# One loop for the capacity search and the second layer's experts: expert q runs in iteration q + 2, its weight low parts and row lists made on VectorE between the steps of the search

### Which function is being tuned?

```python
# first layer: attention over local windows and block summaries, then for each expert e (argmax of gate + bias)
h = np.maximum(x[mask] @ w1[e], 0.0)               # 512 -> 1024
out[mask] = gate_w[mask, None] * (h @ w2[e])       # 1024 -> 512
# second layer
N, D = x.shape                                     # 3072, 512
cap = N // E                                       # 384
logits = x @ w_gate
order = np.argsort(-logits.flatten())
for idx in order:
    tok, e = (int(idx) // E, int(idx) % E)
    if assigned[tok] >= 0 or counts[e] >= cap:
        continue
    assigned[tok] = e
    counts[e] += 1
for e in range(E):
    mask = assigned == e
    h = np.maximum(x[mask] @ w1[e], 0.0)
    out[mask] = h @ w2[e]
```

### What was edited?

- The search and the second layer become one loop of 10 iterations, written out (no hardware loop). Iteration ph does phase ph of the search (ph up to 6), prepares expert r = ph - 1 (row list, gathered rows, weights) and computes expert q = ph - 2. Experts come in the order in which the search closes them.
- On TensorE an iteration is cut into 28 segments of the expert (16 of the hidden values, 12 of the output), and the matmuls of the search stand between them.
- Hidden values are computed transposed, for all 384 rows of an expert at once: 96 matmuls of 384 columns, and no transposes of the hidden values. The outputs are 72 matmuls of 512 columns. There are 12 transposes of rows for an expert.
- Each expert's rows are ranked and listed in its own iteration by a 0/1 tile of 128 x 24 x 128 on VectorE, so the slot table of all rows goes.
- Weights land in the buffer of their low parts, which VectorE then overwrites in place. It takes them (8 units of 1024 columns) between the steps of the search.
- The loads of the first layer's guessed weights are issued ahead of the last store of attention's rows.

The diff at its core (each name of a stage is followed by what it runs):

```diff
+LOWS_AT = [[], [], [], [0, 1], [2], [3], [4], [5]]
...
+        w1_at = sl("w1_landed", [P, 2, KC, F])
+        sl("below_w2", [P, 2 * KC * F])
+        w2_at = sl("w2_landed", [P, 2, FC, DM])
...
+        w1h, w1l = (sb(name, [P, 2, KC, F], F32R) for name in ("w1_high", "w1_low"))
+        w2h, w2l = (sb(name, [P, 2, FC, DM], F32R) for name in ("w2_high", "w2_low"))
...
+            for raw_, src in zip(raw, (w1, w2)):
+                sp.dma_start(raw_[:, :, :], src[0, :, :].rearrange("(c p) f -> p c f", p=P)).then_inc(guess_loaded, 16)
             sp.wait_ge(x_ready, B)
             store_x(B - 1, HP - 1)
...
-            with sp.Fori(0, E - 1) as kk:
-                load_weights(1, Index(kk, 1), Index(kk, 1))
+
+            def load_second(r):
+                sp.wait_ge(eid_ready, r + 1)
+                e = sp.value_load(eids[0:1, r:r + 1], min_val=0, max_val=E - 1)
+                if r >= 2:
+                    sp.wait_ge(hidden_done, FC * (r - 1))
+                sp.dma_start(w1_at[:, r % 2, :, :], w1b[bass.ds(e, 1), :, :].rearrange("o (c p) f -> p (o c) f", p=P)).then_inc(w1_in[r % 2], 16)
+                if r >= 2:
+                    sp.wait_ge(out_done, GT * (r - 1))
+                sp.dma_start(w2_at[:, r % 2, :, :], w2b[bass.ds(e, 1), :, :].rearrange("o (c p) f -> p (o c) f", p=P)).then_inc(w2_in[r % 2], 16)
+
+            for r in range(E):
+                load_second(r)
...
+            def gather_second(r, t):
+                pool.wait_ge(list_ready, r + 1)
+                if r:
+                    pool.wait_ge(rows_turned, GT * (r - 1) + t + 1)
+                col = GT * r + t
+                pool.indirect_dma_start(out=xg2[t][:, :], out_offset=None, in_=y_d[0:N, :],
+                                        in_offset=bass.IndirectOffsetOnAxis(ap=idx2[:, col:col + 1], axis=0)).then_inc(rows_in[t], 16)
+
+            def store_second(q, t):
+                pool.wait_ge(out_copied, GT * q + t + 1)
+                col = GT * q + t
+                pool.indirect_dma_start(out=out[:, :], out_offset=bass.IndirectOffsetOnAxis(ap=idx2[:, col:col + 1], axis=0),
+                                        in_=y2[t][:, :], in_offset=None).then_inc(out_stored[t], 16)
+
+            for ph in range(1, E + 2):
+                q, r = ph - 2, ph - 1
+                if r < E:
+                    for t in range(GT):
+                        gather_second(r, t)
+                if q >= 0:
+                    for t in range(GT):
+                        store_second(q, t)
+            for t in range(GT):
+                pool.wait_ge(out_stored[t], 16 * E)
...
+            def count(ph, t):
+                for j in range(TC):
+                    if j % (TC // 2) == 0:
+                        pe.wait_ge(ge_ready, 2 * STEPS * ph + 2 * t + 1 + j // (TC // 2))
+                    last = mm(bank[7][0:E, 0:KSEARCH], cb[:, j, :], ge[:, j, :], start=j == 0, stop=j == TC - 1)
+                last.then_inc(counted, 1)
+
+            def any_full(ph, t):
+                pe.wait_ge(full_ready, STEPS * ph + t + 1)
+                mm(bank[6][:, 0:KSEARCH], onesb[0:E, :], full[:, :], start=True, stop=True).then_inc(any_done, 1)
...
+            def rank_mine(r):
+                pe.wait_ge(mine_ready, r + 1)
+                mm(bank[5][:, RANK0:RANK0 + TC], tri[:, :], mineb[:, :], start=True, stop=True)
+                mm(bank[5][:, RANK0 + TC:RANK0 + 2 * TC], onesb[:, :], mineb[:, :], start=True, stop=True).then_inc(ranked, 1)
+
+            def list_mine(r):
+                pe.wait_ge(picks_ready, r + 1)
+                for j in range(TC):
+                    last = mm(bank[5][:, SLOT0:SLOT0 + 2 * GT], slot_hot[:, j, :], msel[:, j, :, :].rearrange("p a t -> p (a t)"),
+                              start=j == 0, stop=j == TC - 1)
+                last.then_inc(listed, 1)
+
+            def hidden(q, fc, half):
+                if fc == 0 and half == 0:
+                    pe.wait_ge(xlow_done, GT * (q + 1))
+                    pe.wait_ge(low_done, (W1U + W2U) * q + W1U)
+                if half == 0 and FC * q + fc >= 2:
+                    pe.wait_ge(hlow_done, FC * q + fc - 1)
+                f = slice(P * fc, P * fc + P)
+                for c in range(KC // 2 * half, KC // 2 * half + KC // 2):
+                    for t, (w, a) in enumerate(((w1h, xh2), (w1h, xl2), (w1l, xh2))):
+                        last = mm(bank[fc % 2][:, 0:CAP], w[:, q % 2, c, f], a[:, c, :], start=c == 0 and t == 0, stop=c == KC - 1 and t == 2)
+                if half:
+                    last.then_inc(hidden_done, 1)
+
+            def outward(q, t, part):
+                if part == 0:
+                    if t == 0:
+                        pe.wait_ge(low_done, (W1U + W2U) * (q + 1))
+                    if GT * q + t >= 2:
+                        pe.wait_ge(out_copied, GT * q + t - 1)
+                if t == 0:
+                    pe.wait_ge(hlow_done, FC * q + 2 * part + 2)
+                rows = slice(P * t, P * t + P)
+                for c in range(2 * part, 2 * part + 2):
+                    for n, (a, w) in enumerate(((hh2, w2h), (hh2, w2l), (hl2, w2h))):
+                        last = mm(bank[2 + t % 2][:, :], a[:, c, rows], w[:, q % 2, c, :], start=c == 0 and n == 0, stop=c == FC - 1 and n == 2)
+                if part == 3:
+                    last.then_inc(out_done, 1)
+
+            def turn_rows(r, t):
+                pe.wait_ge(rows_in[t], 16 * (r + 1))
+                pe.wait_ge(xlow_done, GT * r + t)
+                for c in range(KC):
+                    last = tr(bank[4][:, P * c:P * c + P], xg2[t][:, P * c:P * c + P], ident[:, :])
+                last.then_inc(rows_turned, 1)
+
+            for ph in range(E + 2):
+                q, r = ph - 2, ph - 1
+
+                def segment(k):
+                    if k < UPS:
+                        if q >= 0:
+                            hidden(q, k // 2, k % 2)
+                    else:
+                        t, part = (k - UPS) // 4, (k - UPS) % 4
+                        if q >= 0:
+                            outward(q, t, part)
+                        if part == 3 and 0 <= r < E:
+                            turn_rows(r, t)
+
+                for t in range(STEPS):
+                    if t == RANKS_AT and 0 <= r < E:
+                        rank_mine(r)
+                    if t == LIST_AT and 0 <= r < E:
+                        list_mine(r)
+                    if ph < PH:
+                        count(ph, t)
+                    segment(3 * t)
+                    if ph < PH:
+                        any_full(ph, t)
+                    segment(3 * t + 1)
+                    segment(3 * t + 2)
+                if ph < PH:
+                    count_found(ph)
+                segment(SEG - 4)
+                if ph < PH:
+                    spread_rows(ph)
+                segment(SEG - 3)
+                if ph < PH:
+                    rank_ties(ph)
+                segment(SEG - 2)
+                if ph < PH:
+                    count_taken(ph)
+                segment(SEG - 1)
...
+            def hidden_high(q, fc):
+                act.wait_ge(hidden_done, FC * q + fc + 1)
+                nc.scalar.activation(hh2[:, fc, :], bank[fc % 2][:, 0:CAP], ACT.Relu).then_inc(hhigh_done, 1)
+
+            def high_parts(r, units):
+                for u in units:
+                    if u == 0:
+                        act.wait_ge(w1_in[r % 2], 16 * (r // 2 + 1))
+                    if u == W1U:
+                        act.wait_ge(w2_in[r % 2], 16 * (r // 2 + 1))
+                    if u < W1U:
+                        ins = copy(w1h[:, r % 2, u, :], w1_at[:, r % 2, u, :])
+                    else:
+                        c = 2 * (u - W1U)
+                        ins = copy(*(w[:, r % 2, c:c + 2, :].rearrange("p c f -> p (c f)") for w in (w2h, w2_at)))
+                    ins.then_inc(high_done, 1)
+
+            def rows_high(r, t):
+                act.wait_ge(rows_turned, GT * r + t + 1)
+                copy(xh2[:, :, P * t:P * t + P], bank[4][:, :].rearrange("p (c t) -> p c t", c=KC)).then_inc(xhigh_done, 1)
+
+            def copy_out(q, t):
+                act.wait_ge(out_done, GT * q + t + 1)
+                if q:
+                    act.wait_ge(out_stored[t], 16 * q)
+                copy(y2[t][:, :], bank[2 + t % 2][:, :]).then_inc(out_copied, 1)
+
+            for ph in range(E + 2):
+                q, r = ph - 2, ph - 1
+                for fc in range(FC):
+                    if q >= 0:
+                        hidden_high(q, fc)
+                    if fc % 2 and 0 <= r < E:
+                        high_parts(r, [fc // 2])
+                if 0 <= r < E:
+                    high_parts(r, range(W1U, W1U + 2))
+                for t in range(GT):
+                    if q >= 0:
+                        copy_out(q, t)
+                    if 0 <= r < E:
+                        rows_high(r, t)
```

(163 more changed lines are left out.)

290 lines of the change are left out of this document (103 added, 187 removed).

### What did one profiled run look like?

How to read it: one execution, slowest core, us unless ns; L and a number is a source line. 1 busy time by engine, 2 the same in 40 slices (tenths; PEclk the granted TensorE clock), 3 DMA queues, 4 the chain that set the end, 5 groups by cost and what they waited for, 6 DMA issues and landing times.

```text
span 1198.1 us, 23541 instructions
## 1 busy us (share of the span) xinstructions
PE 925.9 (77%) x7460; PEld 761.5 (64%) x7461; DVE 569.3 (48%) x1602; ACT 324.3 (27%) x659; POOL 228.3 (19%) x339
## 2 busy tenths in 40 slices
PE   5999999258999999999943332222269999999995
PEld 4787787246888888888832222222158888888883
DVE  5766657663222222222236677777734444445431
ACT  2555445052222222222230000000023443434420
POOL 5643332011111211112110000000012222222220
PEclk9999999569999999999975555555579999999998
DMA  9668673444111111111111000000023543445300
GB/s 186 132 129 169 122 150 67 154 167 168 36 35 35 44 44 35 35 35 35 44 27 67 0 0 0 0 0 0 0 97 115 185 164 125 147 152 184 114 30 24
DMA packets 45988, 97.48 MB, mean 81 GB/s; under 512 B 7248, under 2 KB 19584, under 8 KB 45952
## 3 DMA queue, kind: packets, MB, share of 16 engines
q1 hardware_dynamic: 27200, 59.55, 17.2%
q0 software_dynamic: 8064, 26.46, 6.7%
q10 hardware_dynamic: 10688, 11.01, 4.6%
HBM read 77.49 MB, written 19.51 MB: 81 GB/s over the span
## 4 chain that ended last, share of the span: by engine, by line
PE 62%; issue 26%; DVE 6%; POOL 2%; DMA 2%; ACT 1%; DVEq 0%; ACTq 0%; SPq 0%; POOLq 0%
PE bank L688 43%; PE bank L600 3%; PE bank L712 3%; PE bank L581 3%; PE bank L641 2%; PE bank L695 2%; PE bank L735 2%; PE bank L618 2%; PE bank L590 1%; DMA q_eye<-in_q 1%; PE bank L728 1%; PE bank L632 1%; DVE ksum L1016 1%; ACT W L896 1%; DVE W L1210 1%
## 5 line engine op out<-in xcount | busy, mean ns | idle before, releaser
L688 PE MATMUL bank<-W,xh 128*128 (+1 forms) x784 | 253.8, 405 | 13.4 <-DVE gates L1216 10.6
L688 PE MATMUL bank<-W,hh 128*128 (+1 forms) x784 | 253.0, 404 | 11.6 <-DVE hl L1223 11.6
L688 PEld LDWEIGHTS bank<-W,xh 128*128 128x128 f32 x784 | 145.7, 191 | 45.9 <-issue 11.2
L688 PEld LDWEIGHTS bank<-W,hh 128*128 128x128 f32 x784 | 145.8, 191 | 44.0 <-issue 10.3
L688 PE MATMUL bank<-W,hl 128*128 (+1 forms) x392 | 156.4, 399 | 0.0
L688 PE MATMUL bank<-W,xl 128*128 (+1 forms) x392 | 155.9, 398 | 0.0
L779 PE MATMUL bank<-ge,cb 128*8 128x16 bf16 x1344 | 42.3, 172 | 106.6 <-DVE ge L1335 106.6
L1223 DVE TENSOR_TENSOR hl<-bank,hh 128x512 fp32r<-128x512 f32 x98 | 63.1, 686 | 96.9 <-ACT hh L896 91.5
L779 PEld LDWEIGHTS bank<-ge,cb 128*8 128x8 bf16 x1344 | 36.1, 83 | 111.9 <-DVE ge L1335 111.9
L896 ACT ACTIVATE xh<-bank 128x512 fp32r<-128x512 f32 x50 | 29.8, 595 | 268.5 <-PE bank L695 268.5
L520 POOL COPY sidx<-idx 128x1 int32 (+1 forms) x49 | 27.3, 556 | 368.4 <-DVE y L1231 249.2
(11 more groups left out here) (238 smaller groups left out, 1322.8 us busy)
## 6 DMA issues: line engine op xcount, KB each, us to landing
raw_w<-in_moe_w SPq DMA_DIRECT2D x20, 2048.0 KB, 9.4
va<-in_v_win SPq DMA_DIRECT2D x16, 585.0 KB, 6.3
k_raw<-in_k SPq DMA_DIRECT2D x16, 384.0 KB, 9.4
q_eye<-in_q ACTq DMA_DIRECT2D x16, 384.0 KB, 7.2
x_rows<-x ACTq DMA_DIRECT2D x12, 384.0 KB, 9.1
x_rows<-x SPq DMA_DIRECT2D x4, 387.0 KB, 7.2
xg<-x_rows,gidx POOLq DMA_INDIRECT x26, 3.4
y_rows<-y,sidx POOLq DMA_INDIRECT x25
```

Of the source, the lines that this page charges most:

```text
L688: last = mm(ps, lhs[a][:, c, :], rhs[b](c), start=c == 0 and t == 0, stop=c == n - 1 and t == 2)
```

### What were the times without the change?

| | |
|---|---|
| median of 3 runs | 1201.26 us (1201.22 to 1201.65) |
| the profiled execution: time, span | 1199.88 us, 1198.1 us |
| TensorE matmul, busy | 925.9 us, 77% of the span |
| TensorE weight load, busy | 761.5 us, 64% |
| VectorE, busy | 569.3 us, 48% |
| ScalarE, busy | 324.3 us, 27% |
| GpSimd, busy | 228.3 us, 19% |
| DMA | 97.48 MB, mean 81 GB/s |

### What happened to the run time?

Change in run time: -2.5%.

The changed kernel takes 1172.09 us (median of 4 runs, 1170.11 to 1173.87) against 1201.45 us for the kernel before, measured beside it; the ratio is 0.975, 95% interval 0.9729 to 0.9772. It is faster by 29 us, less than half of the 65 us that were forecast. Its profiled execution spans 1171.0 us.

The account below looks back on a forecast made before the run. Bound: VectorE, the fuller engine in shared iterations, with round trips and its phase-end chain. Iterations of 32, about 52, five times 60, three times 36, plus 5 us: 497 for 561, so 1201 becomes 1136 us, range 1085 to 1195.

Parts of the forecast that it names:

- a shared iteration of search and expert: Iterations 2 to 6 of the loop: search and expert overlap, neither hiding the other wholly, 60 us each, five times.
- 44 us of work: TensorE in a shared iteration: 34 us for the expert plus 10 us for the search.
- round trips and to VectorE's chain at the end of a phase: Shared iteration: each search step stays a round trip and a phase ends in a VectorE chain, so 60 us were taken.
- the way to the other side: Shared iterations: TensorE, often waiting, gets only half clock; some 80 us each, about 1236 us in all; slower 0.10.
- the 48 us forecast: VectorE's work in a shared iteration: search 22.5 us, low parts, and an estimated 9 us for the row list.
- a phase of the search with preparation: Iteration 1, search and expert preparation without expert matmuls: about 52 us.
- 34 us for an expert: Second layer on TensorE: an expert loses 24 transposes of 0.13 us and comes to some 34 us.
- The end after the last matmul: End of the kernel: 5 us for the last store.
- the old stretch: Kernel before, search and second layer with slot table and fill, from about 637 us to the end: 561 us.
- Iterations 0 and 1: Start of the loop, to the first expert: 32 us and about 52 us, 84 us forecast.
- the three experts without search: Last three iterations of the loop, expert work alone: 36 us each, 108 us forecast.
- The matmuls of 384 columns: Hidden matmuls on TensorE: an expert takes 36 us, not 34, if they wait for weight loads of 188 ns.

Follow-up runs that it names:

- the last two steps of ordering: On the uneven spread: low part of hidden chunk 3 ahead of step 2's marks, 1125.6 us; then two next-expert segments ahead of the first count, row turns and copies earlier, 1114.6 us.
- The uneven spread of segments: Expert segments spread unevenly over the search steps, four while VectorE makes the 0/1 tile, against the kernel with later close and earlier up-weight copies: 1132.1 us.

### Why was the prediction wrong in size?

The direction was right, and so was its reason, that the experts' work hides in the search. But the change gained 29 us where 65 had been forecast (1136 us, range 1085 to 1195, measured 1172.1). The time lay within the range; the size was off by more than half.

**The main cause: a shared iteration of search and expert costs 67 us, not 60.** Five of them took 334.5 us where 300 had been taken, and these 34.5 us are nearly all of the 35 that are missing. The iteration that was taken apart is made of three terms: 46.9 us of TensorE work at full clock, 13.6 us in which TensorE waits, almost all of it for VectorE, and 6.7 us because it works at half clock after its pauses. The forecast had 44 us of work and left 16 us to round trips and to VectorE's chain at the end of a phase. The work was 3 us larger and the waits 2 us smaller; the third term was missing. That iteration had the mildest clock of the five: over all of them the mean is 54.1 us busy and 12.8 us idle.

**The step that failed is the 60 us of a shared iteration, which put the half clock at nothing.** Half clock stood in the prediction only as the way to the other side: either none, or the whole of each shared iteration at half clock and 1236 us. What happened lies between: a granted clock of 0.82 to 0.90 over an iteration, and in the one taken apart 0.53 to 0.66 for 4 to 7 us after each of three pauses of 3 to 4.5 us. With small matmuls added in those pauses the clock was 1.00, and the same expert and search matmuls took 46.9 us in place of 53.6; the kernel got 9.9 us faster for doing more. A second run agrees: with search and expert apart, the same matmuls took 47.0 us; there the expert's ran at a clock of 0.98 to 1.00 and only the small ones of the search at 0.52. The Trainium skill, TensorE: Matmul & The Clock Gate, section "HAM oscillation — how this bites in real kernels", describes a loop whose every pass starts cold after a wait for a DMA. This trace agrees, with waits for VectorE in the DMA's place.

**The waits were real and belonged to named places, not to VectorE's load.** VectorE was busy 45 us of 67, near the 48 us forecast, so over an iteration it was never full. It stood between TensorE and the next step of the search in three places:
- At the head, 4.5 us. With the last weight and row low parts moved behind the next phase's preparation alone, the kernel took 1161.5 us.
- In step 5, 2.9 us. ScalarE copied a unit of weights only behind the last hidden chunk, VectorE waited for it ahead of its marks, and TensorE for the marks. With ScalarE copying each unit one chunk earlier alone, the kernel took 1145.2 us: 26.9 us for a wait of 2.9 in each of five iterations, since the half clock went with it (waits 3.3 us and busy time 2.2 us less an iteration).
- In step 2, 3.2 us, behind the 0/1 tile of 3.35 us. Cutting the tile in three made it worse (1181.3 us). Giving TensorE four segments meanwhile did nothing until the low part it needed next was moved too (from 1132.1 to 1125.6 us, and from 503.8 to 493.8 us from the search to the end).

The first two edits together give iterations of 60.0 us and 1132.1 us. That is the forecast's number and not its terms: 51.5 us busy at a clock of 0.91, and 8.2 us of waits, half of the 16 that it had left.

**What interleaving hides was taken too high.** The forecast had 52 us for a phase of the search with preparation and 34 us for an expert, 86 us in a row, and 60 us together: 26 us hidden in each shared iteration. With search and expert apart in these iterations one took 79 us and the kernel 1225.8 us, so 12 us are hidden, and interleaving brings 53.7 us. It has to pay for the preparation first, which lengthens a phase of the search from 32.0 to 47.4 us.

**Smaller terms.** The end after the last matmul takes 12.4 us and had been set at 5; it was 13.2 us before too, so it moves nothing. That was 7.4 us too little for the new loop, and the old stretch, taken as 561 us and really 569.2, was too short by 8.2 us; the two cancel. So these two misses fell out of the sum by luck. Iterations 0 and 1 took 82.8 us (84 forecast), the three experts without search 110.5 (108).

**The matmuls of 384 columns do not wait for weight loads.** The forecast left this open at 2 us an expert. At 256 columns they take 0.12 us each in place of 0.174, so the loads, 0.19 us each in the trace, do not set the pace even where they last longer than the step from one matmul to the next. The Trainium skill, TensorE: Matmul & The Clock Gate, section "Step-by-step: what each phase is for", says that weight loads are pulled ahead of matmuls in flight when the row groups do not conflict or the load goes to the background weight buffer. These runs agree in that loads of full 128x128 weights start while the matmul before is under way.

**Loading the first guess earlier was worth nothing:** put back, it gave 1172.8 us.

Open: moving the low part regained 2.6 us an iteration of the 4 expected, and the last two steps of ordering left the clock at 0.91 to 0.94. Within the shared iterations the pauses left are of 2 us or less, and which of them still let it fall was not tested. Length alone does not decide it: with the low part moved, the clock of one iteration fell for 3.4 us after 20 us at full clock in which no pause was over 0.45 us and TensorE was busy 18.4 us.

### What carries over to other kernels?

Where two chains are interleaved on one engine, list for each step what every other engine does between the two hand-overs, and in which order: a copy that stood one place too late on ScalarE, which was idle three quarters of the time, cost 5.4 us an iteration here. Price a pause of TensorE at more than its length, because the clock of the work behind it can halve: in the iteration taken apart, 10.6 us of pauses of 3 to 4.5 us brought 6.7 us of half clock, and in two others a pause of 0.6 us was followed by half clock as well. Look at the granted clock right behind each pause rather than at its mean. Compare edits over the stretch that they touch: the stages ahead of it moved by up to 10 us between executions here, more than some edits were worth. Before splitting a long operation in pieces, check that the steps which take the pieces have room; here moving TensorE's own work beside it helped, with everything that work needs.

### What did the runs show that was not expected?

- Useless matmuls in the pauses made the kernel faster: 1162.2 us against 1172.1, with 13.5 us more TensorE work in each of five iterations.
- The uneven spread of segments changed nothing (1132.1 us both) while one low part of 0.56 us stood a step too late; moving it gave 6.5 us (10.0 us from the search to the end). A wait that only changes its name looks like a floor.
- fp32r matmuls with 128x128 weights start every 0.12 us at 256 columns, 0.174 us at 384 and 0.227 us at 512 at full clock, though each weight load lasts 0.19 us in the trace.
